# Mish as one ScalarE table function in PSUM instead of exponential, logarithm and a Newton step, with the engine loops unrolled

### What does this kernel compute?

```python
# x: 1536 x 512, the output of the attention
h = x @ w_in                                    # 512 -> 2048
sp = np.where(h > 20.0, h, np.log1p(np.exp(np.minimum(h, 20.0))))
g = h * np.tanh(sp)                             # mish
x = g @ w_out                                   # 2048 -> 512
# then the experts, for e in range(8), with routing weights P
h = np.maximum(x @ w1[e], 0.0)
out += P[:, e:e + 1] * (h @ w2[e])
```

### What does the change do?

Mish becomes one ScalarE activation that reads a PSUM bank and writes it in place; a second activation copies the bank, rounded, to g_hi. VectorE, no longer GpSimd, makes g_lo from the bank. The exponential, the logarithm, the second exponential and the six VectorE instructions of a tile are gone with their buffers and semaphores. A bank now counts as free when its g_lo is made. All hardware loops of the program, in attention and experts too, become Python loops, so their code is written out in full. Tables of ScalarE are loaded once before the mish layer and once before the routing exponential.

```diff
-            with eng.Fori(0, LOOPS) as it:
+            for it in range(0, LOOPS):
...
-            with pe.Fori(1, E) as e:
+            for e in range(1, E):
...
-                with pe.Fori(1, NX) as c:
+                for c in range(1, NX):
...
-                        first((k + 3) % 2, (k + 3) % 8, x_at, ta(k + 4), hid_used, ta(k + 2))
+                        first((k + 3) % 2, (k + 3) % 8, x_at, ta(k + 4), mish_lo, ta(k + 2))
...
-            def exp_h(k, ta):
+            def mish_high(k, ta, bank):
+
                 act.wait_ge(hid_ready, ta(k + 1))
-                if k >= 2:
-                    act.wait_ge(w_ready, ta(k - 1))
-                bank = tile2_ps if k == 2 else hid[k % 2]
-                act.activation(u_sb[:, k % 2, :], bank, ACT.Exp).then_inc(exp_ready, 1)
-
-            def recip(k, ta):
-
-                act.wait_ge(w_ready, ta(k + 1))
-                if k >= 2:
-                    act.wait_ge(mish_ready, ta(k - 1))
-                act.activation(r_sb[:, k % 2, :], w_sb[:, k % 2, :], ACT.Ln, bias=two[:, 0:1]).then_inc(ln_ready, 1)
-                act.wait_ge(ln_ready, ta(k + 1))
-                act.activation(r_sb[:, k % 2, :], r_sb[:, k % 2, :], ACT.Exp, scale=-1.0).then_inc(r_ready, 1)
-
-            def mish_high(k, ta):
-                act.wait_ge(mish_ready, ta(k + 1))
+                act.activation(bank, bank, ACT.Mish).then_inc(mish_ready, 1)
                 if k >= 4:
                     act.wait_ge(tiles_done, ta(k - 3))
-                act.activation(g_hi[:, k % 4, :], mish[:, k % 2, :], ACT.Copy).then_inc(g_hi_ready, 1)
+                act.wait_ge(mish_ready, ta(k + 1))
+                act.activation(g_hi[:, k % 4, :], bank, ACT.Copy).then_inc(g_hi_ready, 1)
...
+            act.preload_act_table_set("mish")
...
+                    act.preload_act_table_set("natural_log_exp_and_others")
...
-            def mish_front(k, ta):
...
-            def mish_back(k, ta, la):
...
+            def mish_low(k, ta, bank):
+                dve.wait_ge(g_hi_ready, ta(k + 1))
+                dve.tensor_tensor(g_lo[:, k % 4, :], bank, as_f32(g_hi[:, k % 4, :]), ALU.subtract)\
+                   .then_inc(mish_lo, 1)
...
-                for k in range(1, M1 + 1):
+                for k in range(M1):
                     if k == 3 and not first:
                         y_low(c - 1)
-                    if not (last and k == M1):
-                        mish_front(k, ta)
-                    mish_back(k - 1, ta, la)
+                    bank = tile2_ps if first and k == 2 else hid[k % 2]
+                    mish_low(k, ta, bank)
```

More of the change, by code:

```diff
@@ L26 @@
 GAP = 2.0 ** 34
-MISH_CAP = 485165195.40979
 EPS = 1e-9
@@ L181, in _ @@
                   .then_inc(heads_loaded[h % 2], 16)
-            with sp.Fori(2, BH // 2) as i:
+            for i in range(2, BH // 2):
                 for slot in range(2):
@@ L266, in _ @@
             split(5, static)
-            with pool.Fori(0, BH // 4 - 2) as it:
+            for it in range(0, BH // 4 - 2):
                 at = lambda v, per: v + it * per
@@ L400, in _ @@
                 step(n, lambda v, per: v)
-            with pe.Fori(0, LOOPS) as it:
+            for it in range(0, LOOPS):
                 for n in range(LOOP0, LOOP0 + PERIOD):
@@ L661, in feed_forward @@
         g_lo = sb("g_lo", [P, 4, NC], F32R)
[L662 to L668, removed]
         out_sb = sb("out_sb", [P, TT, NC])
@@ L671, in feed_forward @@
         gate_st = sb("gate_st", [P, CT, P], F32R)
-        two = sb("two", [P, 1])
         ones = sb("ones", [P, P])
@@ L689, in feed_forward @@
         slice_hi = sem("slice_hi")
[L690 to L695, removed]
         mish_ready = sem("mish_ready")
-        hid_used = sem("hid_used")
         g_hi_ready = sem("g_hi_ready")
@@ L729, in _ @@
             sp.dma_start(gate_raw[:, :, :], w_gate).then_inc(gate_loaded, 16)
-            with sp.Fori(0, 5) as it:
+            for it in range(0, 5):
                 for u in range(8, 16):
                     load(u, ((it + 1) % 2) * 8 + (u - 8), lambda v, per: v + it * per)
-            with sp.Fori(0, E) as it:
+            for it in range(0, E):
                 for u in range(USES1, USES1 + 8):
@@ L750, in _ @@
         def _(pool):
-            pool.memset(two[:, :], 2.0).then_inc(gate_ready, 1)
             pool.memset(ones[:, :], 1.0).then_inc(gate_ready, 1)
             slice_low(pool, 4, static)
[L755 to L761, removed]
+            for it in range(0, NX):
                 at2 = lambda v, per: v + it * (2 * per)
                 for k in range(M1):
-                    mish_low(k, at)
                     slice_low(pool, k + 5, at2)
@@ L767, in _ @@
             round_high(pool, gate_st[:, :, :], gate_raw[:, :, :], ones[:, 0:1]).then_inc(gate_ready, 1)
-            pool.wait_ge(gate_ready, 3)
+            pool.wait_ge(gate_ready, 2)
             pool.tensor_tensor(gate_st[:, :, 32:64], gate_raw[:, :, 32:64], as_f32(gate_st[:, :, 32:64]),
@@ L772, in _ @@
                 slice_low(pool, u, static)
-            with pool.Fori(0, E - 1) as it:
+            for it in range(0, E - 1):
                 at = lambda v, per: v + it * per
@@ L811, in mish_chunk @@
                         if k + 3 < M1 + 2:
-                            first((k + 3) % 2, (k + 3) % 8, 0, ta(k + 4), hid_used, ta(k + 2))
+                            first((k + 3) % 2, (k + 3) % 8, 0, ta(k + 4), mish_lo, ta(k + 2))
                     else:
                         x_at = c * NC if k + 3 < M1 else c * NC + NC
-                        first((k + 3) % 2, (k + 3) % 8, x_at, ta(k + 4), hid_used, ta(k + 2))
+                        first((k + 3) % 2, (k + 3) % 8, x_at, ta(k + 4), mish_lo, ta(k + 2))
                     second_mish(k, ta, (lambda v: 4 * c - 4 + v) if not isinstance(c, int) or c >= 1 else None)
             mish_chunk(0, False)
-            with pe.Fori(1, NX - 1) as c:
+            for c in range(1, NX - 1):
                 mish_chunk(c, False)
@@ L823, in gate_logits @@
             def gate_logits(c):
-                pe.wait_ge(gate_ready, 4)
+                pe.wait_ge(gate_ready, 3)
                 pe.wait_ge(acc_used, 4 * c + 4)
@@ L944, in y_high @@
                     act.activation(x_hi[:, i, bass.ds(c * NC, NC)], acc[i][:, :], ACT.Copy).then_inc(y_hi_ready, 1)
[L946 to L949, removed]
+            act.preload_act_table_set("mish")
+            mish_high(0, static_tile, hid[0])
             slice_high(4, static, None)
-            exp_h(2, static_tile)
-            recip(1, static_tile)
-            mish_high(0, static_tile)
+            mish_high(1, static_tile, hid[1])
+            mish_high(2, static_tile, tile2_ps)
             for u in range(5, 8):
@@ L969, in mish_chunk @@
                     if not (last and k >= M1):
-                        exp_h(k, ta)
+                        mish_high(k, ta, hid[k % 2])
                     elif k < M1 + 2:
                         expert_high(k - M1, 0)
[L973 to L976, removed]
                     if k == 2 + M1:
@@ L979, in mish_chunk @@
                     slice_high(k + 5, lambda v, per: v + c * (2 * per), ta(k - 2))
-            with act.Fori(0, NX - 1) as c:
+            for c in range(0, NX - 1):
                 mish_chunk(c, False)
@@ L1019, in _ @@
             refill(0)
-            with act.Fori(1, E - 1) as e:
+            for e in range(1, E - 1):
                 expert_high(0, e * NX)
@@ L1077, in mish_chunk @@
                 ta = lambda v: v + c * M1
-                la = lambda v: v + c * (2 * M1)
-                for k in range(1, M1 + 1):
+                for k in range(M1):
                     if k == 3 and not first:
                         y_low(c - 1)
-                    if not (last and k == M1):
-                        mish_front(k, ta)
-                    mish_back(k - 1, ta, la)
+                    bank = tile2_ps if first and k == 2 else hid[k % 2]
+                    mish_low(k, ta, bank)
             def expert_low(j, m):
@@ L1091, in expert_low @@
                    .then_inc(expert_lo, 1)
-            mish_front(0, static_tile)
             mish_chunk(0, True, False)
-            with dve.Fori(1, NX - 1) as c:
+            for c in range(1, NX - 1):
                 mish_chunk(c, False, False)
@@ L1187, in _ @@
             dve.wait_ge(acc_used, 4 * (NX + NX))
-            with dve.Fori(1, E) as e:
+            for e in range(1, E):
                 for c in range(NX):
```

### What did one profiled run look like?

One profiled execution on the slowest core, in us unless ns is written; L12 is line 12 of the kernel. 1 busy time (PEld: TensorE's weight loads), 2 busy tenths in 40 slices (PEclk: granted clock), 3 DMA queues, 4 the chain that ended last, 5 costly groups with the idle time before them and its releaser, 6 DMA issues.

```text
span 1668.0 us, 21200 instructions
## 1 busy us (share of the span) xinstructions
PE 1606.0 (96%) x7409; PEld 1328.8 (80%) x7409; DVE 777.1 (47%) x1156; ACT 562.5 (34%) x956; POOL 528.3 (32%) x288
## 2 busy tenths in 40 slices
PE   8899999898998989999999999999999999999999
PEld 6788888666776778888888888888888888888887
DVE  6899988899999973321111111111111111111111
ACT  6678777555555541121121112112112112112111
POOL 7657745466666670031021022012013004004000
PEclk8899999999999999999999999999999999999999
DMA  4111110322222230011011011002002003001000
GB/s 145 49 62 58 68 53 1 110 87 88 76 76 76 89 102 12 1 64 38 0 51 50 0 38 62 0 26 75 0 13 88 0 0 101 0 0 50 25 25 25
DMA packets 25243, 78.55 MB, mean 47 GB/s; under 512 B 2928, under 2 KB 5104, under 8 KB 25200
## 3 DMA queue, kind: packets, MB, share of 16 engines
q1 hardware_dynamic: 25200, 78.00, 13.9%
HBM read 74.85 MB, written 3.15 MB: 47 GB/s over the span
## 4 chain that ended last, share of the span: by engine, by line
PE 63%; POOL 12%; issue 7%; POOLq 0%; DVE 0%; DVEq 0%
PE ps L866 10%; PE ps L867 10%; PE ps L868 10%; PE wide_ps L618 10%; PE wide_ps L619 10%; PE wide_ps L620 10%; POOL g_lo L757 4%; POOL w_lo_early L746 4%; POOL w_lo_late L746 4%; PE wide_ps L832 0%; PE wide_ps L831 0%; PE wide_ps L854 0%; POOLq L745 0%; PE ps L795 0%; PE ps L796 0%
## 5 line engine op out<-in xcount | busy, mean ns | idle before, releaser
L1089 DVE SCALAR_TENSOR_TENSOR g_lo<-wide_ps,g_hi 128x512 fp32r<-128x512 f32 x192 | 132.8, 692 | 769.0 <-ACT g_hi L960 769.0
L960 ACT ACTIVATE g_hi<-wide_ps 128x512 fp32r<-128x512 f32 x192 | 115.0, 599 | 867.5 <-PE wide_ps L620 867.2
L746 POOL TENSOR_TENSOR w_lo_early<-staged,w_hi_early 128x1024 fp32r<-128x1024 f32 x52 | 135.4, 2603 | 701.6 <-ACT w_hi_early L916 701.6
L618 PE MATMUL wide_ps<-x_hi,w_hi_early 128*128 128x512 f32 (+1 forms) x480 | 187.2, 390 | 1.8 <-DVE t_sb L1048 1.4
L618 PE MATMUL wide_ps<-x_hi,w_hi_late 128*128 128x512 f32 (+1 forms) x480 | 187.2, 390 | 0.0
L619 PE MATMUL wide_ps<-x_lo,w_hi_late 128*128 128x512 f32 (+1 forms) x480 | 187.0, 390 | 0.0
L620 PE MATMUL wide_ps<-x_hi,w_lo_late 128*128 128x512 f32 (+1 forms) x480 | 186.8, 389 | 0.0
L620 PE MATMUL wide_ps<-x_hi,w_lo_early 128*128 128x512 f32 (+1 forms) x480 | 186.8, 389 | 0.0
L619 PE MATMUL wide_ps<-x_lo,w_hi_early 128*128 128x512 f32 (+1 forms) x480 | 186.8, 389 | 0.0
L746 POOL TENSOR_TENSOR w_lo_late<-staged,w_hi_late 128x1024 fp32r<-128x1024 f32 x56 | 143.6, 2570 | 87.7 <-ACT w_hi_late L916 87.7
L866 PE MATMUL ps<-w_hi_late,g_hi 128*128 128x512 f32 x384 | 149.9, 390 | 0.0
(11 more groups left out here) (135 smaller groups left out, 2866.6 us busy)
## 6 DMA issues: line engine op xcount, KB each, us to landing
staged<-slices SPq DMA_DIRECT2D x108, 512.0 KB, 3.3
q_raw<-q_t SPq DMA_DIRECT2D x16, 384.0 KB, 3.1
k_raw<-k_t SPq DMA_DIRECT2D x16, 384.0 KB, 3.7
v_raw<-v_p SPq DMA_DIRECT2D x16, 192.0 KB, 3.7
out<-out_sb SPq DMA_DIRECT2D x12, 256.0 KB, 2.1
w_raw<-slices SPq DMA_DIRECT2D x4, 512.0 KB, 6.8
gate_raw<-w_gate SPq DMA_DIRECT2D x1, 256.0 KB, 6.8
p_raw<-proj_rows SPq DMA_DIRECT2D x1, 128.0 KB, 3.3
```

Source lines behind the costliest of these rows:

```text
L618: pe.matmul(dst, w_hi[:, cols], shared.x_hi[:, c, xs], start=(c == 0), stop=False)
L746: pool.tensor_tensor(w_lo[u % 8], staged[:, u % 4, :], as_f32(w_hi[u % 8]), ALU.subtract)\
L960: act.activation(g_hi[:, j % 4, :], hid[j % 2][:, :], ACT.Relu).then_inc(expert_hi, 1)
L1089: dve.scalar_tensor_tensor(out=g_lo[:, j % 4, :], in0=hid[j % 2][:, :], scalar=0.0, in1=as_f32(g_hi[:, j % 4, :]), op0=ALU.max, op1=ALU.su ...
```

### How fast was the old version?

| what | value |
|---|---|
| time, median of 3 runs | 1668.18 us (lowest 1662.67, highest 7298.81) |
| span of the profiled execution | 1668.0 us |
| PE busy | 1606.0 us (96%), 7409 matmuls |
| DVE busy | 777.1 us (47%) |
| ACT busy | 562.5 us (34%) |
| POOL busy | 528.3 us (32%) |
| instruction queues q8 and q14 | 24 and 19 packets, 0.39 and 0.16 MB |
| chain that ended last | PE 63%, POOL 12%, issue 7% |

### What did the forecast say?

VectorE was taken to bound the mish layer before the change and TensorE after it. The layer's 54 us less, with attention and experts unchanged and unrolling counted as 0, gave 1613 us, range 1603 to 1628 us.

### Did it help?

Run time went down by 2.9%.

The changed kernel takes 1618.49 us (median of 4 runs, 1615.41 to 1620.36) against 1667.31 us before. The ratio is 0.9706, with a 95% interval of 0.969 to 0.9722: 49 us faster. One of the 4 runs of the kernel before took 7298.81 us and is left out of the ratio; without it the median before is 1666.44 us.

The account below looks back on a forecast made before the run.

Parts of the forecast that it names:

- The main cause: Mish layer: VectorE sets the pace at 6.25 us a tile; changed, TensorE limits at 5.43 us, about 38 us gained.
- the 2.62 us of one VectorE instruction: Mish layer before the change: VectorE's costliest instruction alone takes 2.62 us a tile.
- The size: Mish layer from tile 3 to the stage's end: 1140 matmuls, 258 us instead of 312.1, 54 us less.
- the start: Start of the mish layer: filling the pipeline gives part of the gain beyond the pace; almost no waits stay.
- The ends of chunks: Two chunk ends in the mish layer, one showing 5.26 us of waiting and a slow start: almost no waits stay.
- Writing out the loops: All hardware loops: unrolling counted as 0, with perhaps 2 us gained at loop edges.
- The experts: Expert layer: keeps its work, running without a gap at 5.43 us for 24 matmuls.

### Why the prediction came out as it did

**The main cause, forecast rightly: VectorE set the pace of the mish layer, and the change frees TensorE to run at its own.** Before, TensorE did 192 matmuls in 50 us there, with VectorE busy for 48.90 of them; after, it did 223, the rate of the expert layer. The layer shrank by 49.8 us, which is all of the 49.5 us between the two spans. With only the two VectorE instructions of the Newton step left out of the kernel before, it took 1614.3 us against 1667.3 us, although exponential, logarithm, GpSimd's share and the hardware loops stayed. So the limit was neither the load of ScalarE nor the place of g_lo. That run made a tile's chain shorter too. Against the chain's length speaks that five VectorE instructions with one input in PSUM, put back into the changed kernel's chain (3.4 us a tile), left TensorE's pace as it was: a chunk took 87.6 us against 87.5 us.

**What the prediction did not see: why VectorE was slow.** It took the 2.62 us of one VectorE instruction as its price. The instruction's shortest execution is 0.69 us; the rest was standing still behind GpSimd's split of the weights, which ran at the same time. Of 6.3 us of VectorE a tile, about 3.9 us were work (the sum of the shortest executions), under TensorE's 5.43 us. With half of that GpSimd instruction left out and all VectorE work in place, the kernel took 1625.6 us: 42 us of the gain without taking a single instruction from VectorE. Conversely, five VectorE instructions a tile added to the changed kernel brought it from 1618.5 to 1637.3 us with both inputs in SBUF and to 1623.0 us with one input in PSUM. The forecast held by luck in this point: the change takes away all four VectorE instructions with two SBUF inputs, together with the other two, and the one that it adds reads PSUM. The Trainium skill (SBUF — State Buffer, Who interferes with whom) puts the contention down to the second SBUF input and the issue order. The two kernels with five added instructions agree on the input, and on the order so do the rows of the one with both inputs in SBUF: the five took 3.10 us where GpSimd's split came during the last of them, and 5.28 us where it came in their middle.

**The size: 54 us less from the layer was forecast, 49.8 us came.** The term that failed is the start. The prediction counted 258 us from the fourth hidden tile on, and said that almost none of TensorE's waits would stay, as the new chain is shorter. One stayed and grew: TensorE waits 3.63 us before the fourth hidden tile (1.43 us before), because ScalarE, in its program order, first loads the mish table (1.28 us) and then rounds a weight slice that waits for its DMA, ahead of the mish of the second tile. After that wait the granted clock fell: from 306.74 us on, matmuls that had followed each other every 0.23 us came every 0.43 us, the lower of the clock's two levels (1.2 against 2.4 GHz), for about 3.4 us, with a mean granted clock of 0.83 from 300 to 310 us. The longer wait is 2.2 us of the missing 4 us, and the stretch from the fourth tile on took about 260 us instead of 258. Counted to the first second product, the start took 10.7 us before as after, so it gained nothing. With that slice rounded after the second mish the wait was 1.49 us, no matmul was slow, and the layer took 262.7 instead of 266.5 us, 3.8 us less, which is nearly all of the missing 4 us; the kernel took 1614.6 us, 3.9 us less. The Trainium skill (ScalarE: Activation LUTs, What ACT_TABLE_LOAD costs) gives about 1283 ns for the load itself; the trace's 1.28 us agrees.

**The ends of chunks: right.** The two waits of 5.26 us each for the split of the sums are gone, and no second product of the layer waits. With them went the slow matmuls behind them: the granted clock from 415 to 425 us was 0.71 before and is 1.00 after.

**Writing out the loops: counted as nothing, with perhaps 2 us gained at loop edges; right.** With this part of the change alone the kernel took 1666.2 us, ratio 0.9995 (0.9985 to 1.0005). The instruction queue moved 0.97 instead of 0.39 MB and TensorE was busy 300 of 300 us in the experts with the loops and without. The share of "issue" on the chain that ended last fell from 7% to 3% while the time stayed as it was, so it was not time lost to loops. The Trainium skill (Runtime: NRT & Kernel Launch, Instruction fetch mechanics) says that instructions stream in blocks at mostly hidden cost, and that branches out of the fetched blocks stall; this case agrees with the first, and the kernel with its loops shows no cost of the second.

**The experts: nearly right.** They were to stay as they were. They took 1.3 us more, with a wait of 1.02 us for the routing matrix, which the kernel with only its loops written out does not have. On the critical chain of the changed kernel a second table load (1.28 us, from 600.92 us) stands right ahead of the routing exponential, which leads to the row that TensorE waits for. That it sets the wait fits, but no run took it away.

### What carries over to other kernels?

When an elementwise instruction lasts several times its shortest execution, look at what GpSimd does in the same microseconds before you count instructions: a VectorE instruction with both inputs in SBUF stood behind GpSimd (2.77 instead of 0.69 us), one with an input in PSUM did not (0.68 us). Here fewer VectorE instructions and a shorter GpSimd one each brought most of the gain, and with an input in PSUM added instructions cost nothing in the pace. And where a pipeline fills, walk through each engine's program order: a ScalarE instruction that waits for a DMA ahead of the second tile cost 3.8 us of the layer, with the clock that fell after it.

### What did the runs show of the hardware that was not expected?

- The mish function, in place in a PSUM bank, took 584 ns for 128x512, against 597 ns for the copy to SBUF and for the exponential.
- What the contention costs depends on when GpSimd's instruction comes, and that could change within a run. With five two-input VectorE instructions a tile, GpSimd's split took 2.74 us in the first chunk and 2.77 us in the second, instead of 2.40; the five took 3.10 us at full pace in the first, where the split came during the last of them, and 5.28 us in the second, where it came in their middle, until about 490 us.
- One SBUF input instead of two did not always spare a VectorE instruction. The one that makes v_sb, 0.42 us at its shortest, took 0.78 us on average in the kernel without the Newton step and ended there about 0.3 us behind GpSimd's split.
- Halving GpSimd's columns took its instruction from about 2.8 to 1.7 us and not to half, and the VectorE instruction behind it lost the same microsecond.
- TensorE's clock fell after a wait of 3.63 us, and in the kernel before after one of 5.26 us, but in the kernel that differs from the changed one by one moved instruction it did not fall after one of 1.49 us.
